# Expert tiles of 124 rows in blocks of 620, another order of the first loads, and two reciprocals placed otherwise

**Trace summary.** The page is one execution under the profiler, slowest core; times in us unless marked ns, Lnnn a source line. Parts: engine busy times, 40 slices in busy tenths (PEclk is TensorE's granted clock), DMA queues, the critical chain, the costliest instruction groups (busy, mean ns, idle before and its releaser), DMA issues.

```text
span 803.6 us, 18523 instructions
## 1 busy us (share of the span) xinstructions
PE 765.3 (95%) x6658; PEld 623.9 (78%) x6658; DVE 496.8 (62%) x1236; ACT 391.2 (49%) x835; POOL 382.9 (48%) x440
## 2 busy tenths in 40 slices
PE   4887999999999998998999999999999999999995
PEld 2336676776776665978898998998998988988984
DVE  5997998998999897875436235235344344354311
ACT  5986888888888776505334133223232232242200
POOL 0007999899899784045334224324414413423412
PEclk9996999999999999999999999999999999999999
DMA  7785343353353373219623714704804804713213
GB/s 165 225 232 130 111 133 105 104 160 106 106 159 97 94 224 132 70 34 305 195 112 66 212 65 75 249 17 78 261 4 77 259 11 77 253 26 65 41 16 50
DMA packets 51575, 98.49 MB, mean 123 GB/s; under 512 B 12720, under 2 KB 21552, under 8 KB 51504
## 3 DMA queue, kind: packets, MB, share of 16 engines
q1 hardware_dynamic: 39920, 74.55, 30.1%
q0 software_dynamic: 10720, 22.72, 14.3%
q10 hardware_dynamic: 864, 0.29, 0.2%
HBM read 66.38 MB, written 20.53 MB: 108 GB/s over the span
## 4 chain that ended last, share of the span: by engine, by line
PE 84%; DMA 5%; ACT 4%; issue 3%; DVE 2%; POOL 1%; ACTq 0%; POOLq 0%; DVEq 0%
PE ps L768 28%; PE po L782 24%; PE po L680 11%; PE ps L598 9%; PE pt L625 6%; DMA out_rows<-ys,iscat 2%; ACT work L1320 2%; PE pt L604 2%; ACT work L1301 2%; DMA slab<-work 2%; PE pt L639 1%; PE pt L612 1%; DMA work<-in_pcol 1%; DVE ns L937 1%; PE ps L574 1%
## 5 line engine op out<-in xcount | busy, mean ns | idle before, releaser
L768 PE MATMUL ps<-xT,whi 128*128 128x320 f32 (+1 forms) x960 | 164.3, 309 | 3.2 <-ACT xT L1470 3.2
L782 PE MATMUL po<-whi,hT 128*128 128x512 f32 x640 | 159.9, 395 | 0.0
L768 PEld LDWEIGHTS ps<-xT,whi 128*128 128x128 f32 x960 | 145.7, 189 | 4.1 <-ACT xT L1470 2.4
L1481 ACT ACTIVATE hT<-ps 128x320 fp32r<-128x320 f32 x112 | 49.0, 437 | 200.6 <-PE ps L768 185.2
L1244 DVE SCALAR_TENSOR_TENSOR hT<-ps,hT 128x320 fp32r<-128x320 f32 x112 | 55.0, 491 | 137.7 <-ACT hT L1481 124.2
L782 PEld LDWEIGHTS po<-whi,hT 128*128 128x128 f32 x640 | 118.2, 188 | 24.6 <-DVE hT L1080 0.4
L1544 POOL TENSOR_SCALAR work<-work,rcp 128x576 f32<-128x576 f32 (+1 forms) x160 | 117.6, 745 | 25.9 <-DVE rcp L950 25.8
L937 DVE CUSTOM_DVE_ANT_0 ns<-ps,slab 128x576 f32<-128x576 f32 (+1 forms) x160 | 119.8, 749 | 9.6 <-PE ps L598 6.7
L1336 ACT ACTIVATE work<-ns,nmax 128x576 f32<-128x576 f32 (+1 forms) x160 | 123.1, 769 | 4.3 <-DVE nmax L937 4.2
L1584 POOL DMA_INDIRECT xg<-x_rows,igath x38 | 42.3, 1112 | 166.7 <-PE pt L604 79.4
L1597 POOL DMA_INDIRECT out_rows<-ys,iscat x35 | 60.0, 1714 | 98.2 <-DMA out_rows<-ys,iscat 67.2
(11 more groups left out here) (185 smaller groups left out, 1112.5 us busy)
## 6 DMA issues: line engine op xcount, KB each, us to landing
wraw<-in_mw SPq DMA_DIRECT2D x64, 512.0 KB, 9.0
slab<-work SPq DMA_DIRECT2D x36, 288.0 KB, 3.7
qraw<-in_qT SPq DMA_DIRECT2D x64, 144.0 KB, 2.8
vs<-in_v SPq DMA_DIRECT2D x32, 160.0 KB, 2.3
out_rows<-zeros SPq DMA_DIRECT2D x32, 152.0 KB
kraw<-in_kT SPq DMA_DIRECT2D x64, 72.0 KB, 2.3
x_rows<-xnat SPq DMA_DIRECT2D x8, 576.0 KB, 4.3
xg<-x_rows,igath POOLq DMA_INDIRECT x38, 7.4
```

The costliest lines, as they stand in the source:

```text
L768: mm = nc.tensor.matmul(ps[n % 4 // 2][:, n % 2, 0:w], w1s[i][pw][:, c, f * P:(f + 1) * P], x[px][:, c, :], start=j == 0 and c == 0, stop= ...
L782: mm = nc.tensor.matmul(po[:, (i + t) % 2, :], hT[px][:, c, t * P:(t + 1) * P], w2s[i][pw][:, c, :], start=j == 0 and c == 0, stop=j == 2 ...
```

**Timings so far.**

- time, median of 3 runs: 806.74 us (804.79 to 808.91)
- profiled execution: its own time: 805.76 us
- its span in the trace: 803.6 us
- TensorE busy: 765.3 us, 95%
- TensorE weight load busy: 623.9 us, 78%
- VectorE busy: 496.8 us, 62%
- ScalarE busy: 391.2 us, 49%
- GpSimd busy: 382.9 us, 48%
- first products, high weights, 960 records: 164.3 us
- second products, high weights, 640 records: 159.9 us
- share of TensorE in the chain that ended last: 84%

**Task.**

```python
scores = scale * np.matmul(q, k.transpose(0, 1, 3, 2))
x = (psi_rel / psi_i)[..., None]
bias = np.maximum(x @ w1 + b1, 0.0) @ w2
scores = scores + bias.transpose(2, 0, 1)[None, :, :, :]
attn = np.exp(scores - np.max(scores, axis=-1, keepdims=True))
attn = attn / (np.sum(attn, axis=-1, keepdims=True) + 1e-09)
x = np.matmul(attn, v)                      # then tokens x 512
...
logits = x @ w_gate
noisy_logits = logits + np.log1p(np.exp(x @ w_noise)) * noise
top2 = np.argpartition(-noisy_logits, 2, axis=1)[:, :2]
...
for e in range(E):
    for k in range(2):
        mask = top2[:, k] == e
        h = np.maximum(x[mask] @ w1[e], 0.0)
        out[mask] += top2_w[mask, k, None] * (h @ w2[e])
```

**Patch.** A tile has 124 rows of an expert and a block 620, so that half a block is 310 rows. The indirect transfers still move 128 lanes; the last four are padding. Tile and lane of a position come from a multiplication and a rounding by a large constant in place of a bit mask. The hidden values lie in one flat buffer, and the second products take 128 of its columns from each tile's start (four belong to the next tile), save at edges, where they take 124. The first loads are ordered otherwise, and ScalarE scales the second bias table. In head 0 the reciprocal of the tiles 2 and 3 stands before the maximum of tile 4, and GpSimd prepares q and k of head 2 after two more scalings.

```diff
...
 BT = 5
-BLK = BT * P
+ROWS = P - 4
+BLK = BT * ROWS
 HB = BLK // 2
...
 XLATE = {2: 3, 4: 4}
-HA = XB * P
+HA = XB * ROWS
+MAGIC = 1.5 * 2 ** 23
 NLA, NLB = BT - XB, NL - BT
...
                 sp.dma_start(rw[x * HID:(x + 1) * HID, :], rtab[x * HID:(x + 1) * HID, at:at + WIDE]).then_inc(c_loaded, 16)
-            sp.dma_start(cst[:, :], consts).then_inc(p_loaded, 16)
+            sp.dma_start(w1col[:, :], w1c).then_inc(c_loaded, 16)
+            sp.dma_start(b1col[:, :], b1c).then_inc(c_loaded, 16)
+            sp.dma_start(cst[:, 0:P], consts[:, 0:P]).then_inc(p_loaded, 16)
             sp.dma_start(r8raw[:, :], rcp8).then_inc(p_loaded, 16)
             sp.dma_start(w2blk[:, :], w2b).then_inc(w2_loaded, 16)
+            sp.wait_ge(c_loaded, CONSTS)
+            sp.dma_start(cst[:, P:C_END], consts[:, P:C_END]).then_inc(tri_loaded, 16)
 
...
 
-            sp.wait_ge(zero_done, 1)
-            sp.dma_start(xw[N:N + P, :], zeros[:, 0:NE]).then_inc(w_stored, 16)
             for n in range(B * H):
+                if n == 0:
+                    load_qk(2)
+                if n == 1:
+                    sp.wait_ge(zero_done, 1)
+                    sp.dma_start(xw[N:N + P, :], zeros[:, 0:NE]).then_inc(w_stored, 16)
                 if n >= 4:
...
                 sp.dma_start(vs[n % 4][:, :, :], v[n, :, :].rearrange("p (k d) -> p k d", k=NU)).then_inc(v_loaded[n % 4], 16)
-                if n + 2 < B * H:
+                if 0 < n < B * H - 2:
                     load_qk(n + 2)
...
                 for c in range(CD):
-                    mm = tr(pt[i][:, c * P:(c + 1) * P], xg[t][:, c * P:(c + 1) * P], P)
+                    mm = tr(pt[i][:, c * ROWS:(c + 1) * ROWS], xg[t][0:ROWS, c * P:(c + 1) * P], ROWS)
                 mm.then_inc(xg_taken, 1)
...
 
-            def second(i, t, fresh=None):
+            def second(i, t, fresh=None, edge=False):
                 for j, (px, pw) in enumerate(PASSES):
...
                             pe.wait_ge(hhi_done, fresh - (c == 0))
-                        mm = nc.tensor.matmul(po[:, (i + t) % 2, :], hT[px][:, c, t * P:(t + 1) * P],
+                        at, m = c * BLK + t * ROWS, ROWS if edge or (t == BT - 1 and c == CF - 1) else P
+                        mm = nc.tensor.matmul(po[0:m, (i + t) % 2, :], hT[px][:, at:at + m],
                                               w2s[i][pw][:, c, :],
...
                 pe.wait_ge(y_done, C_Y + t - 1)
-                second(0, t, CF if t == 0 else None)
+                second(0, t, CF if t == 0 else None, t == XB - 1)
                 if t == 1:
...
             nc.vector.tensor_scalar(rw, rw, w1col[:, 0:1], None, ALU.mult).then_inc(rw_done, 1)
-            nc.vector.tensor_scalar(bp, bp, b1col[:, 0:1], None, ALU.mult).then_inc(rw_done, 1)
             dve.wait_ge(p_loaded, 32)
...
                         x_evac(*piece_with(x))
+                if t == NU - 1:
+                    recip(t - 1)
                 ttr(t)
-                if t >= 2 and (t - 2) % NU in RAT:
+                if t >= 2 and (t - 2) % NU in RAT and t != NU:
                     recip(t - 2)
...
 
+            def to_tile(which):
+                after(V.tensor_scalar(near[:, which], posk[:, which], 1.0 / ROWS, 0.5 / ROWS - 0.5, ALU.mult, ALU.add))
+                after(V.tensor_scalar(tileq[:, which], near[:, which], MAGIC, None, ALU.add))
+                after(V.tensor_scalar(hcol[:, which], tileq[:, which], -MAGIC, None, ALU.add))
+
+            def tile_and_lane(which):
+                to_tile(which)
+                after(V.scalar_tensor_tensor(out=lof[:, which], in0=hcol[:, which], scalar=float(-ROWS), in1=posk[:, which],
+                                             op0=ALU.mult, op1=ALU.add))
+
             def xlow0(t, src):
                 dve.wait_ge(xhi_done, t + 1)
-                cols = slice(t * P, (t + 1) * P)
-                V.tensor_tensor(xTa[1][:, :, cols], src.rearrange("p (c t) -> p c t", c=CD),
+                cols = slice(t * ROWS, (t + 1) * ROWS)
+                V.tensor_tensor(xTa[1][:, :, cols], src[:, 0:CD * ROWS].rearrange("p (c t) -> p c t", c=CD),
                                 xTa[0][:, :, cols].bitcast(F32), ALU.subtract).then_inc(xlo_done, 1)
...
                 dve.wait_ge(hhi_done, n + 1)
-                V.scalar_tensor_tensor(out=hT[1][:, f, cols], in0=ps[n % 4 // 2][:, n % 2, 0:cols.stop - cols.start], scalar=0.0,
-                                       in1=hT[0][:, f, cols].bitcast(F32), op0=ALU.max, op1=ALU.subtract)\
+                V.scalar_tensor_tensor(out=hC[1][:, f, cols], in0=ps[n % 4 // 2][:, n % 2, 0:cols.stop - cols.start], scalar=0.0,
+                                       in1=hC[0][:, f, cols].bitcast(F32), op0=ALU.max, op1=ALU.subtract)\
                     .then_inc(hlo_done, 1)
...
             after(V.tensor_scalar(posk[:, early], posk[:, early], -1.0, None, ALU.add))
-            after(V.tensor_copy(poski[:, early], posk[:, early]))
-            after(V.tensor_scalar(loi[:, early], poski[:, early], P - 1, None, ALU.bitwise_and))
-            after(V.tensor_copy(lof[:, early], loi[:, early]))
-            after(V.tensor_tensor(hcol[:, early], posk[:, early], lof[:, early], ALU.subtract))
+            tile_and_lane(early)
             dve.wait_ge(consts_done, 5)
...
             NTHR = len(range(0, NT, BT))
-            after(V.tensor_tensor(over[:, :, :], inc[:, :, NT - 1:NT].broadcast_to([P, NE, NTHR]),
-                                  thr[:, 0:NT:BT].rearrange("p (a t) -> p a t", a=1).broadcast_to([P, NE, NTHR]),
-                                  ALU.is_gt))
+            after(V.scalar_tensor_tensor(out=over[:, :, :], in0=thr[:, 0:NT:BT].rearrange("p (a t) -> p a t", a=1)
+                                         .broadcast_to([P, NE, NTHR]), scalar=ROWS / P,
+                                         in1=inc[:, :, NT - 1:NT].broadcast_to([P, NE, NTHR]),
+                                         op0=ALU.mult, op1=ALU.is_lt))
             after(V.reduce_sum(nblk[:, :], over[:, :, :], AX.X))
...
                 dve.wait_ge(xhi_done, g + 1)
-                cols = slice(t * P, (t + 1) * P)
-                V.tensor_tensor(xT[1][:, :, cols], pt[i][:, :].rearrange("p (c t) -> p c t", c=CD),
+                cols = slice(t * ROWS, (t + 1) * ROWS)
+                V.tensor_tensor(xT[1][:, :, cols], pt[i][:, 0:CD * ROWS].rearrange("p (c t) -> p c t", c=CD),
                                 xT[0][:, :, cols].bitcast(F32), ALU.subtract).then_inc(xlo_done, 1)
...
         def _(act):
-            act.dma_start(w1col[:, :], w1c).then_inc(c_loaded, 16)
-            act.dma_start(b1col[:, :], b1c).then_inc(c_loaded, 16)
             for x in range(GQ):
...
 
+            act.wait_ge(c_loaded, CONSTS)
+            nc.scalar.activation(bp, bp, ACT.Copy, scale=b1col[:, 0:1]).then_inc(rw_done, 1)
             act.wait_ge(rw_done, 2)
...
                 act.wait_ge(xg_taken, g + 1)
-                nc.scalar.activation(xT[0][:, :, t * P:(t + 1) * P], pt[i][:, :].rearrange("p (c t) -> p c t", c=CD),
+                nc.scalar.activation(xT[0][:, :, t * ROWS:(t + 1) * ROWS],
+                                     pt[i][:, 0:CD * ROWS].rearrange("p (c t) -> p c t", c=CD),
                                      ACT.Copy).then_inc(xhi_done, 1)
...
             pool.wait_ge(p_loaded, 32)
+            pool.wait_ge(tri_loaded, 16)
 
...
                 nc.gpsimd.tensor_copy(iotab[:, :], iota).then_inc(consts_done, 1)
-                nc.gpsimd.tensor_scalar(colv[:, :], iota[:, 0:NL], float(P), None, ALU.mult).then_inc(consts_done, 1)
+                nc.gpsimd.tensor_copy(colv[:, :], iota[:, 0:NL]).then_inc(consts_done, 1)
                 pool.wait_ge(consts_done, 2)
...
                 norm(n * NU + 1)
-                if ahead:
+                if ahead and n:
                     high(n + 2)
...
                 norm(n * NU + 3)
+                if n == 0:
+                    high(2)
                 if ahead:
...
```

More of the change, by code:

```diff
@@ L277, in build @@
         posk = cut([P, 2 * NT])
-        poski = cut([P, 2 * NT], I32)
-        loi = cut([P, 2 * NT], I32)
+        near = cut([P, 2 * NT])
+        tileq = cut([P, 2 * NT])
         over = cut([P, NE, len(range(0, NT, BT))])
@@ L292, in build @@
             tmp("apart", [P, 240])
-            hT = [tmp(f"hT{i}", [P, CF, BLK], F32R) for i in range(2)]
+            hT = [tmp(f"hT{i}", [P, CF * BLK], F32R) for i in range(2)]
+            hC = [h[:, :].rearrange("p (c t) -> p c t", c=CF) for h in hT]
             xT = [tmp(f"xT{i}", [P, CD, BLK], F32R) for i in range(2)]
@@ L340, in build @@
         p_loaded = sem("p_loaded")
+        tri_loaded = sem("tri_loaded")
         pid_done = sem("pid_done")
@@ L753, in xtr0 @@
                 for c in range(CD):
-                    mm = tr(dst[:, c * P:(c + 1) * P], xg[t][:, c * P:(c + 1) * P], P)
+                    mm = tr(dst[:, c * ROWS:(c + 1) * ROWS], xg[t][0:ROWS, c * P:(c + 1) * P], ROWS)
```

(14 more changed lines are left out.)

**Forecast.** TensorE was taken to bound the expert blocks, busy 58.00 of 58.00 us. The sum was 806.7 - 5.6 (seven blocks) - 0.7 (first block) - 1.5 (start) = about 799 us, range 794.5 to 803.5.

**Effect.** Change in run time: -0.66%.

The changed kernel takes 802.05 us (median of 10 runs, 798.94 to 803.65) and the kernel before 806.95 us (10 runs, 804.79 to 809.69): a ratio of 0.9934, with a 95% interval of 0.992 to 0.9948. So it is faster by 0.66%, in the range that was forecast, though 3 us above the 799 us in its middle.

The account below looks back on a forecast made before the run.

Parts of the forecast that it names:

- First products, 310 columns for 320: Seven expert blocks behind the first: 192 products each lose 10 moving columns at 0.42 ns a column, 5.6 us.
- The change does not alter the second products.: Expert blocks: the second products still stream 512 columns of w2, so no time was counted for them.
- The transposes: Transposes to 124 columns were said to bring at most 0.3 us more.
- rows read at such offsets: Risk named: rows at offsets of 124 x 4 bytes might be read more slowly and eat the gain; no separate chance.
- The first block: First expert block: 96 products lose 12 columns and 96 lose 8, 0.8 us before waits; 0.7 us in the sum.
- Less what its routing waits swallow: First expert block: its routing waits take an unstated part of the 0.8 us gained by shorter first products.
- The start: Bias tables: ScalarE issues the last load some 0.9 us sooner and takes over the second scaling; 1.5 us counted.
- the later stores might cost something: Start: SyncE's added waits delay its q, k and bias stores; the last, 6.06 us long, still precedes the first full head.
- Nothing for the reciprocals in head 0.: Head 0 of attention: the reciprocals were counted as worth nothing.
- The tail of scatters is not touched.: End of the kernel: the scatters keep their time, so nothing was counted there.
- More blocks for an expert with over 620 rows: Strongest way to be slower: experts with 621 to 640 rows add two blocks, some 913 us; slower overall 0.13.

**Why the prediction was right in its total, and where its terms were wrong.**

The measured cause is the one forecast: the expert blocks are bound by TensorE, and 620-row blocks give its first products fewer columns. With the 124-row tiles alone the kernel took 802.94 us, a ratio of 0.9944, against 0.9934 for the whole change. With everything but the tiles it was at 0.9985, an interval that just touches 1.

The terms fit less well than the total. The forecast adds 5.6 us for seven blocks, 0.7 us for the first block and 1.5 us for the start, 7.8 us in all. In the profiled executions these three places gave 4.16, 0.02 and -0.49 us, which is 3.7 us. Head 0, which was put at nothing, gave 2.12 us, and the later heads and the tail took back 0.9 us. That the total still came out inside the range is in part luck: with all that was changed in and around head 0 put back alone, the kernel took 805.11 us, a ratio of 0.9961, and that is 803.8 us on the 806.95 us of before, just above the range.

Point by point:

- **First products, 310 columns for 320, forecast 5.6 us in seven blocks.** Right. A block's 192 of them went from 28.16 to 27.40 us, 0.76 us a block or 5.3 us in seven. The 0.42 ns a column taken from two widths of the same trace held.
- **"The change does not alter the second products."** This step failed. Their shapes are nearly the same, but their stationary operand starts at multiples of 496 bytes. A block's 120 went from 27.54 to 27.79 us, 0.25 us a block. The transposes gave 0.07 us. So seven blocks, from the second one's start to the last one's second products, gained 4.16 us and not 5.6. With the chunks of hidden values laid 640 elements apart, the tile that starts on a 64-byte border took 5.51 us again, the one 32 bytes past it 5.60 us. The prediction named rows read at such offsets as a risk, but put no price on them; they cost some 1.75 us in seven blocks.
- **The first block, forecast 0.7 us.** It gained 0.02 us. Its first products are shorter, but the chain in it leaves TensorE for VectorE's weight splits and one-hot rows and for GpSimd's gathers, and these did not get shorter. "Less what its routing waits swallow" was nearly all of it in these two executions. In both, TensorE's granted clock also stood at 0.50 for 3.4 us in the late half, where 96 first products took 12.77 us before and 12.73 us after. In four of the twelve executions with 124-row tiles it stayed at full: the 96 products took 11.24 us and the block 65.1 to 65.4 us, not 66.9. Neither execution with 128-row tiles was free of the fall, so what the shorter tiles are worth there at full clock is not shown.
- **The start, forecast 1.5 us.** This step failed: nothing of it arrived. The hidden rows do start 1.27 us sooner. But the order that brings the tables sooner puts 283 KB of constants behind them, into the stretch in which the bias stores begin, and SyncE issues its first store at 14.93 us with the row ready since 12.71 us. The fifth bias row comes 0.80 us later than before, and the fifth maximum of head 0, which needs the last rows, starts 0.49 us later. Over ten executions with one start or the other it begins between 65.72 and 67.64 us, with means of 66.3 us for the old start (three) and 66.8 us for the new one (seven), so no gain shows and a loss is not certain. With head 0 as before, the new start made the tiles alone slower, 805.11 us for 802.94 us; with the new head 0, undoing the start gave 803.03 us, no faster than the change. That the first store's late issue is not all of it was shown: with that store issued at 12.71 us the fifth row came 2.67 us sooner, and the maximum still started at 67.32 us. The prediction had seen that the later stores might cost something, and gave it no number.
- **"Nothing for the reciprocals in head 0."** This failed too, and by luck made up for the start. From the fifth maximum to the first gate product the kernel went from 73.40 to 71.28 us. Before, VectorE had two reciprocals behind a maximum that waited 2.42 us for a DMA, and GpSimd stood before a wait for q of head 2 with two scalings behind it. Now both waits are filled, and GpSimd's four scalings run without a break. It takes both halves: with the reciprocals alone put back the kernel took 804.1 us, with GpSimd's order and the loads for it alone put back 804.63 us, against 802.37 us for the changed kernel on the same chip. The stretch took 74.16 us with the first put back and 71.63 us with the second, but the second had TensorE's clock at 0.50 for only 3.4 us, where the changed kernel had it there for 6.8 us. About 1 us of the 2.1 us goes with that clock, which was low for 13.6 us before; with the same code here as the change and 13.7 us at 0.50 another kernel took 72.42 us.
- **"The tail of scatters is not touched."** Not quite: the stretch from the last block's second products to the end grew from 36.15 to 36.61 us. The four scatters in its chain took 4.76, 4.71, 4.97 and 4.78 us against 4.81, 4.71, 4.66 and 4.75 us before, which is most of it. It need not be chance: the tail took 36.3 to 37.3 us in all twelve profiled executions with 124-row tiles, and 36.15 and 36.19 us in the two with 128-row tiles. The cause stays open. So do the 0.45 us that the later heads gave back; that stretch varied from 184.9 to 185.9 us over the executions.
- **More blocks for an expert with over 620 rows.** It did not happen: the loop runs its seven blocks behind the first as before.

No version that was tried clearly beats the change. The nearest, with spread chunks and four loads issued one at a time behind the first stores, took 801.46 us, a ratio of 0.9935 (0.9921 to 0.9948), the same as the change's 0.9934.

**What to carry to other kernels.**

In a stage where one engine is busy without a gap, the price per column from two widths in the same trace predicts the worth of a smaller tile well, but look at every operand whose start address moves with the tile size, not only at shapes. A lead won at the start of a stage that keeps its DMA engines busy may be worth nothing: here 1.27 us were gone before the stage ended, so see what the new order moves into the stretch behind it. Where an engine must wait in its order for a transfer, look for short work behind the wait that others need, and put it ahead; then see whether the engine that receives it stands before a wait of its own, since here either half alone gave little. And before the stretches of two traces are compared, lay their granted clocks side by side: a part put back can look harmless because the clock was kinder to that one execution.

**What the runs showed of the hardware.**

- The time of a matmul depends a little on where its stationary float32r operand starts in the partition: 24 products of 128 by 512 took 5.51 us at a multiple of 64 bytes, 5.53 us at 48 and 5.60 us at 32 bytes past one, the same in the traces of two kernels. The Trainium skill ("SBUF — State Buffer", section "Operand start alignment") says which starts are legal and that its runs timed nothing, so it neither foretells nor contradicts this.
- A weight load of 124 columns took 183 ns and one of 128 took 188 ns: no step between them.
- After one short idle time of TensorE in head 0, the granted clock stood at 0.50 for 3.4, 6.8 or 13.7 us; with the same code it was 6.8 us in most executions and 13.7 us in one. In the first block's late half, 96 first products of 248 columns took 12.73 us in the changed kernel, whose clock there averaged 0.87, and 11.24 us in the kernel with spread chunks, which kept 1.00. That is a chance of 1.5 us, larger than most of the parts weighed here.
